# Loading the fifth attention pair ahead of the first weights, with another order of the attention-only stretch

### What does this kernel compute?

```python
q_d, k_d, v_d = means of q, k, v over 4 neighbouring positions      # (2, 8, 144, 64)
out_d = softmax(q_d @ k_d.T / 8) @ v_d                              # repeated 4 times along the sequence
mask = abs(pos[:, None] - pos[None, :]) < 4
out_local = softmax(where(mask, q @ k.T / 8, -1e9)) @ v             # 576 positions
x = (out_up + out_local) as (1152, 512)
h = x @ w_in                                                        # (512, 2048)
x = where(h > 0, h, exp(min(h, 0)) - 1) @ w_out                     # (2048, 512)
p = domain_probs / (sum(domain_probs) + 1e-9)
out = sum over e of p[:, e] * (relu(x @ w1[e]) @ w2[e])             # w1[e]: (512, 1024)
```

### What does the change do?

SyncE loads q of the first pair and leaves its k to ScalarE's queue. The fifth pair's q and k are issued ahead of the first two weight blocks, not behind them. The first pair's pooled qT is reduced from PSUM on VectorE, unscaled, rather than from ScalarE's scaled copy; the factor 1/8 moves into the scale of its exponential and its maxima (`pooled_scale`), and ScalarE's copy of qT for that pair waits for this reduction. The fills go from 9 and 5 matmuls to 8 and 3. The calls in each engine's list for the pairs that run alone stand in another order, and the opened groups too.

```diff
--- before.py
+++ after.py
@@ -87,7 +87,7 @@
 
 
 
-FILL_INPUTS, FILL_SUMS = 9, 5
+FILL_INPUTS, FILL_SUMS = 8, 3
 OUT_CREDIT, Y_CREDIT, DOWN2_CREDIT, UNIT_CREDIT = 2, len(MOE_BANKS), len(DOWN2_BANKS), PAIRS2
 
 
@@ -288,6 +288,10 @@
             return u % 2 if isinstance(u, int) and u < HALF_PAIRS else 0
 
 
+        def pooled_scale(u):
+
+            return (HD ** -0.5 if isinstance(u, int) and u == 0 else 1.0) / FACTOR ** 2
+
         def groups_before1(w):
             return GROUPS1 * w
 
@@ -301,10 +305,17 @@
 
         @block.sync
         def _(sp):
+            def load_q(u):
+                for h in range(2):
+                    sp.dma_start(q_in[held(u)][:, :, HD * h:HD * (h + 1)], q_pairs[u][:, :, h, :]).then_inc(q_loaded[held(u)], 16)
+
+            def load_k(u):
+                for h in range(2):
+                    sp.dma_start(k_in[held(u)][:, :, HD * h:HD * (h + 1)], k_pairs[u][:, :, h, :]).then_inc(k_loaded[held(u)], 16)
+
             def load_qk(u):
-                for src, dst, loaded in ((q_pairs[u], q_in[held(u)], q_loaded), (k_pairs[u], k_in[held(u)], k_loaded)):
-                    for h in range(2):
-                        sp.dma_start(dst[:, :, HD * h:HD * (h + 1)], src[:, :, h, :]).then_inc(loaded[held(u)], 16)
+                load_q(u)
+                load_k(u)
 
             def load_v(u):
                 sp.dma_start(v_in[held(u)], v_pooled[u]).then_inc(v_loaded[held(u)], 16)
@@ -337,7 +348,7 @@
                 sp.wait_ge(wb_lo_ready, FC * (w + 1))
                 sp.dma_start(wb_raw[:], source).then_inc(wb_loaded, 16)
 
-            load_qk(0)
+            load_q(0)
             load_qk(1)
             load_v(0)
             load_qk(2)
@@ -345,10 +356,10 @@
             load_qk(3)
             load_v(2)
             load_v(3)
+            qk_used(0)
+            load_qk(HALF_PAIRS)
             sp.dma_start(wa_raw[:], w_in_v[0]).then_inc(wa_loaded, 16)
             sp.dma_start(wb_raw[:], w_out_v[0]).then_inc(wb_loaded, 16)
-            qk_used(0)
-            load_qk(HALF_PAIRS)
             v_used(0)
             load_v(HALF_PAIRS)
             with sp.Fori(0, HALF_PAIRS - 1) as i:
@@ -771,60 +782,59 @@
             turn_k(0)
             fill(FILL_SUMS, 5)
             score(0, 0, ALONE)
-            pe.wait_ge(qT_copied, 1)
-            turn_q(1)
             pe.wait_ge(band_ready, 1)
             score(0, 1, ALONE)
             turn_k(1)
+            pe.wait_ge(qT_copied, 1)
+            turn_q(1)
             score(0, 2, ALONE)
+            turn_attn(0, 0, ALONE)
             score(1, 0, ALONE)
-            turn_attn(0, 0, ALONE)
             pe.wait_ge(qT_copied, 2)
             turn_q(2)
             score(1, 1, ALONE)
-            turn_attn(0, 1, ALONE)
             pe.wait_ge(attnT_p_copied, 2)
             turn_k(2)
+            turn_attn(0, 1, ALONE)
             turn_attn(0, 2, ALONE)
             score(1, 2, ALONE)
+            turn_attn(1, 0, ALONE)
             score(2, 0, ALONE)
             mix(0, ALONE)
-            turn_attn(1, 0, ALONE)
-            score(2, 1, ALONE)
             pe.wait_ge(qT_copied, 3)
             pe.wait_ge(attnT_copied, 3)
             turn_q(3)
+            score(2, 1, ALONE)
             pe.wait_ge(attnT_p_copied, 4)
             turn_k(3)
             turn_attn(1, 1, ALONE)
             score(2, 2, ALONE)
             turn_attn(1, 2, ALONE)
+            turn_attn(2, 0, ALONE)
             score(3, 0, ALONE)
-            turn_attn(2, 0, ALONE)
             mix(1, ALONE)
+            score(3, 1, ALONE)
             turn_attn(2, 1, ALONE)
-            score(3, 1, ALONE)
             score(3, 2, ALONE)
             turn_attn(2, 2, ALONE)
             turn_attn(3, 0, ALONE)
             mix(2, ALONE)
-            turn_attn(3, 1, ALONE)
             pe.wait_ge(exp_done, 3 * HALF_PAIRS)
             turn_q(HALF_PAIRS)
+            turn_attn(3, 1, ALONE)
             pe.wait_ge(attnT_p_copied, 2 * HALF_PAIRS)
             turn_k(HALF_PAIRS)
             turn_attn(3, 2, ALONE)
             pe.wait_ge(out_free, 6 + OUT_CREDIT)
-            open_groups(0, 0, 0, 3, 2)
+            open_groups(0, 0, 0, 2, 3)
             mix(3, ALONE)
-            open_groups(0, 0, 1, 2)
-            open_groups(0, 0, 0, 1)
-            open_groups(0, 0, 2, 2)
-            open_groups(0, 0, 1, 1)
-            open_groups(0, 0, 0, 0)
-            open_groups(0, 0, 1, 0, 3)
-            open_groups(0, 0, 2, 1, 0, 3)
-            open_groups(0, 0, 3, *range(OPEN[0]))
+            open_groups(0, 0, 0, 0, 1)
+            open_groups(0, 0, 1, 2, 1, 0)
+            open_groups(0, 0, 2, 2, 0, 1)
+            open_groups(0, 0, 1, 3)
+            open_groups(0, 0, 3, 0, 1)
+            open_groups(0, 0, 2, 3)
+            open_groups(0, 0, 3, 2, 3)
 
             mixed_block1(0, HALF_PAIRS)
             with pe.Fori(1, BLOCKS1) as i:
@@ -848,6 +858,8 @@
             def copy_qT(u, mode):
                 first = IN_BANKS[mode][0]
                 act.wait_ge(q_turned, u + 1)
+                if isinstance(u, int) and u == 0:
+                    act.wait_ge(qTs_ready, 1)
 
                 nc.scalar.activation(qT[slot(u)].rearrange("p (a n) -> p a n", a=2), psum[:, first:first + 2, 0:HALF], ACT.Copy,
                                      scale=HD ** -0.5).then_inc(qT_copied, 1)
@@ -858,7 +870,7 @@
                 act.wait_ge(max_ready, 3 * u + j + 1)
                 if mode == ALONE and u > 0:
                     act.wait_ge(attn_turned, 4 * (u - 1) + (1, 2, 4)[j])
-                out, width, scale = (attn_p, POOLED, 1.0 / FACTOR ** 2) if j == 0 else (attn, WIN, 1.0)
+                out, width, scale = (attn_p, POOLED, pooled_scale(u)) if j == 0 else (attn, WIN, 1.0)
                 c0, c1 = SPANS[j] if j else (0, NPQ)
                 for c in range(c0, c1):
                     stat = STATS[j].start + c - c0
@@ -1074,21 +1086,23 @@
                 act.wait_ge(wa_loaded, 16)
                 nc.scalar.copy(wa_hi[:, c, :], wa_raw[:, c, :]).then_inc(wa_hi_ready, 1)
 
+            for h in range(2):
+                act.dma_start(k_in[0][:, :, HD * h:HD * (h + 1)], k_pairs[0][:, :, h, :]).then_inc(k_loaded[0], 16)
             copy_qT(0, ALONE)
+            exponentiate(0, 0, ALONE)
             copy_qT(1, ALONE)
-            exponentiate(0, 0, ALONE)
             exponentiate(0, 1, ALONE)
             exponentiate(0, 2, ALONE)
+            copy_qT(2, ALONE)
             exponentiate(1, 0, ALONE)
-            copy_qT(2, ALONE)
+            exponentiate(1, 1, ALONE)
             copy_attnT(0, 1, ALONE)
-            exponentiate(1, 1, ALONE)
             copy_attnT(0, 2, ALONE)
             exponentiate(1, 2, ALONE)
+            exponentiate(2, 0, ALONE)
             copy_pooled(0, ALONE)
-            exponentiate(2, 0, ALONE)
+            copy_qT(3, ALONE)
             split_x(0, 0, 0)
-            copy_qT(3, ALONE)
             copy_attnT(1, 1, ALONE)
             exponentiate(2, 1, ALONE)
             copy_attnT(1, 2, ALONE)
@@ -1096,23 +1110,23 @@
             exponentiate(3, 0, ALONE)
             copy_pooled(1, ALONE)
             copy_attnT(2, 1, ALONE)
-            split_x(1, 0, 1)
             exponentiate(3, 1, ALONE)
             copy_attnT(2, 2, ALONE)
             exponentiate(3, 2, ALONE)
+            split_x(1, 0, 1)
             first_wa(0)
             copy_pooled(2, ALONE)
+            copy_qT(HALF_PAIRS, MIXED)
             copy_attnT(3, 1, ALONE)
-            copy_qT(HALF_PAIRS, MIXED)
-            split_x(2, 0, 2)
             copy_attnT(3, 2, ALONE)
             first_wa(1)
+            split_x(2, 0, 2)
             first_wa(2)
-            first_wa(3)
             copy_pooled(3, ALONE)
             split_wb(0, 0)
+            first_wa(3)
+            split_x(3, 0, 3)
             split_wb(0, 1)
-            split_x(3, 0, 3)
             split_wb(0, 2)
             split_wb(0, 3)
 
@@ -1175,13 +1189,12 @@
                 nc.vector.tensor_reduce(kTs[slot(u)], kT[slot(u)].rearrange("p (j r) -> p j r", r=FACTOR), X, ALU.add
                                         ).then_inc(kTs_ready, 1)
 
-            def take_first_kTs():
-
-                first = IN_BANKS[MIXED][1]
-                dve.wait_ge(k_turned, 1)
-                nc.vector.tensor_reduce(kTs[0].rearrange("p (a j) -> p a j", a=2),
+            def take_first_sums(first, turned, sums_, ready):
+
+                dve.wait_ge(turned, 1)
+                nc.vector.tensor_reduce(sums_[0][:, 0:POOLED].rearrange("p (a j) -> p a j", a=2),
                                         psum[:, first:first + 2, 0:HALF].rearrange("p a (j r) -> p a j r", r=FACTOR), X, ALU.add
-                                        ).then_inc(kTs_ready, 1)
+                                        ).then_inc(ready, 1)
 
             def take_qTs(u):
 
@@ -1202,7 +1215,7 @@
                                         X, ALU.max, negate=True).then_inc(max_ready if j else max_p_ready, 1)
                 if j == 0:
```

(38 more changed lines are left out.)

### What did one profiled run look like?

How to read it: one execution, slowest core, us unless ns; L and a number is a source line. 1 busy time by engine, 2 the same in 40 slices (tenths; PEclk the granted TensorE clock), 3 DMA queues, 4 the chain that set the end, 5 groups by cost and what they waited for, 6 DMA issues and landing times.

```text
span 648.9 us, 13048 instructions
## 1 busy us (share of the span) xinstructions
PE 639.9 (99%) x4746; PEld 593.5 (91%) x4746; DVE 345.6 (53%) x764; ACT 285.7 (44%) x778; POOL 322.5 (50%) x278
## 2 busy tenths in 40 slices
PE   8999999999999999999999999999999999999998
PEld 5789999999999999998898899899899899889986
DVE  5866454545457787764553454454355255265342
ACT  4878474747385685563133142152052152142210
POOL 3674535353498799889337138047055064160200
PEclk9999999999999999999999999999999999999999
DMA  9945424241113112303003002011011011010012
GB/s 187 246 99 146 127 80 126 80 104 65 66 66 130 65 66 71 124 1 116 16 2 130 0 25 105 0 65 65 0 65 65 0 65 65 1 66 1 1 49 97
DMA packets 51491, 46.13 MB, mean 71 GB/s; under 512 B 31616, under 2 KB 33920, under 8 KB 51456
## 3 DMA queue, kind: packets, MB, share of 16 engines
q1 hardware_dynamic: 51456, 45.67, 23.4%
HBM read 43.30 MB, written 2.36 MB: 70 GB/s over the span
## 4 chain that ended last, share of the span: by engine, by line
PE 94%; ACT 2%; DVE 2%; issue 0%; DVEq 0%; ACTq 0%
PE psum L513 16%; PE psum L515 16%; PE psum L514 16%; PE psum L585 11%; PE psum L587 11%; PE psum L589 11%; PE psum L655 2%; PE psum L654 2%; PE psum L653 2%; PE psum L505 1%; PE psum L431 1%; PE psum L445 1%; PE psum L499 1%; PE psum L460 1%; PE psum L389 1%; PE psum L480 1%
## 5 line engine op out<-in xcount | busy, mean ns | idle before, releaser
L1615 POOL TENSOR_TENSOR wb_lo<-wb_raw,wb_hi 128x512 fp32r<-128x512 f32 x64 | 81.7, 1292 | 183.1 <-ACT wb_hi L899 183.1
L1425 DVE SCALAR_TENSOR_TENSOR o_acc<-psum,gate_now,o_acc 128x512 f32<-128x512 f32 x72 | 54.0, 750 | 127.1 <-PE psum L515 127.0
L515 PE MATMUL psum<-wb_hi,h_lo 128*128 128x512 f32 x288 | 112.3, 390 | 0.0
L514 PE MATMUL psum<-wb_lo,h_hi 128*128 128x512 f32 x288 | 112.2, 390 | 0.0
L513 PE MATMUL psum<-wb_hi,h_hi 128*128 128x512 f32 x288 | 112.0, 389 | 0.0
L1009 ACT ACTIVATE h_hi<-psum 128x320 fp32r<-128x320 f32 (+1 forms) x128 | 52.4, 411 | 87.4 <-DVE psum L1397 40.3
L1615 POOL TENSOR_TENSOR wa_lo<-wa_raw,wa_hi 128x512 fp32r<-128x512 f32 x60 | 77.5, 1317 | 16.9 <-ACT wa_hi L940 16.9
L1015 ACT COPY sums<-psum 128x256 f32<-128x256 f32 (+1 forms) x32 | 12.8, 400 | 155.1 <-PE psum L589 155.1
L589 PE MATMUL psum<-x_hi,wa_lo 128*128 128x256 f32 (+2 forms) x228 | 67.4, 296 | 0.0
L587 PE MATMUL psum<-x_lo,wa_hi 128*128 128x256 f32 (+2 forms) x228 | 67.3, 295 | 0.0
L585 PE MATMUL psum<-x_hi,wa_hi 128*128 128x256 f32 (+2 forms) x228 | 67.2, 295 | 0.0
(11 more groups left out here) (194 smaller groups left out, 1680.8 us busy)
## 6 DMA issues: line engine op xcount, KB each, us to landing
wa_raw<-in_moe_w_in SPq DMA_DIRECT2D x8, 1024.0 KB, 5.5
wb_raw<-in_moe_w_out SPq DMA_DIRECT2D x8, 1024.0 KB, 5.1
wa_raw<-in_moe_w SPq DMA_DIRECT2D x8, 1024.0 KB, 4.9
wb_raw<-in_moe_w SPq DMA_DIRECT2D x8, 1024.0 KB, 5.0
out<-o_acc SPq DMA_DIRECT2D x9, 256.0 KB, 2.0
q_in<-in_q SPq DMA_DIRECT2D x10, 144.0 KB, 4.6
k_in<-in_k SPq DMA_DIRECT2D x10, 144.0 KB, 4.6
v_in<-in_v SPq DMA_DIRECT2D x5, 288.0 KB
```

The costliest lines, as they stand in the source:

```text
L514: nc.tensor.matmul(bank_cols, w_hi(n), x_lo_(n), start=False, stop=False)
L515: last = nc.tensor.matmul(bank_cols, w_lo(n), x_hi_(n), start=False, stop=(n == chunks - 1))
L1425: nc.vector.scalar_tensor_tensor(o_acc[:, m, :], psum[:, DOWN2_BANKS[(MT * half + m) % 2], :], gate_now[:, m:m + 1], o_acc[:, m, :], ALU.m ...
L1615: nc.gpsimd.tensor_tensor(lo[:, c, :], raw[:, c, :], hi[:, c, :].bitcast(F32), ALU.subtract).then_inc(lo_ready, 1)
```

### How long did it take before?

| what | value |
|---|---|
| time before, median of 3 runs (lowest, highest) | 649.85 us (649.79, 650.88) |
| the profiled execution: its own time, its span | 650.72 us, 648.9 us |
| TensorE busy over the span | 639.9 us (99%) |
| ScalarE, VectorE, GpSimd busy | 285.7, 345.6, 322.5 us |
| first fill, first turn of q, first score matmul start | 1.20, 5.02, 8.41 us |
| loads of q for the first pair: from issue to landing | 2.7 us (median) |
| last exponential of the fourth pair ends | 38.10 us |
| first cast of the first weights (wa_hi) starts on ScalarE | 37.98 us |
| first matmul with weights starts | 40.73 us |
| first score of the fifth pair starts (after the opened groups) | 49.30 us |

### Faster or slower?

The edit hardly moved the run time (-0.43%).

| kernel | median (lowest, highest), runs | ratio to the kernel before, 95% interval |
|---|---|---|
| before | 650.04 us (649.79, 650.89), 6 | |
| after | 647.38 us (647.27, 647.84), 6 | 0.9957 [0.9944, 0.997] |

The change takes 0.43% off, 2.7 us between the medians (the interval of the ratio allows 2.0 to 3.6 us of 650.04). The profiled execution after took 647.40 us. Its span is 645.6 us, 3.3 us under that before; the profiled execution before was one of the longer ones of its kernel, 650.72 us.

The account below looks back on a forecast made before the run. TensorE is full from 49.3 us on, so the prediction counted how much earlier the fifth pair's score starts: 1.1 us from the start plus 1.2 us from gaps, 2.3 us, giving 647.6 us, range 646.1 to 649.7 us.

Parts of the forecast that it names:

- The sum: Up to the fifth pair's first score: 1.1 us for the opening plus 1.2 us of TensorE's idle time, 2.3 us.
- The gaps: TensorE's short waits between 10 and 40 us, 3.6 us idle: another call order wins about a third, 1.2 us.
- The start: Chain into the first score: one fill (0.45 us) and ScalarE's qT copy (0.76 us) go; 1.1 us counted.
- The weights: First weight block lands near 33 us, not 30, behind 576 KB of q and k; should cost nothing.
- The way to a slower end: In-order engine lists: late operations ahead of urgent ones, waits of 0.5 to 1 us, 651.3 us; slower chance 0.08.

### Why was the prediction right, and where it was wrong?

**The time.** 647.6 us was forecast and 647.38 measured, in the range and on the side forecast. The sum was 1.1 us for the start and 1.2 us for the order. Its total is good by luck: its two terms aren't, one was nearly nothing and the other twice its size, and their errors cancelled.

**The main cause is the order of the calls in the engines' lists together with the early loads of the fifth pair's q and k.** With both of them and the old start (9 and 5 fills, k behind q in SyncE's queue, the pooled qT from ScalarE's copy) the kernel took 647.70 us, 0.9955 of the kernel before [0.9939, 0.9972], against 0.9957 for the whole change. The new order alone, with the loads where they were, took 648.95 us, a ratio of 0.9978 [0.9968, 0.9987], about 1.4 us. The early loads alone took 650.79 us, 1.000. So the loads are worth 1.25 us in the new order (648.95 less 647.70; 1.5 us by the ratios) and nothing in the old one. With the new start it is about the same: the whole change without the early loads took 648.68 us, 1.1 to 1.3 us more than with them (1.0 by the ratios).

**The gaps: the right mechanism, forecast at half its size.** The prediction counted 1.2 us, a third of the 3.6 us that TensorE stood idle between 10 and 40 us. With the order and the loads alone the idle time of these stretches fell to 1.9 us. The way from the first score to the fifth pair's shrank from 40.9 to 38.4 us, 2.5 us. From the first score to the fifth pair's TensorE stood idle for 3.7 us before and 1.9 us now. So half of the idle time went, not a third, and that is 1.9 of the 2.5 us. The other 0.7 us went from the time that the profile counts as busy (37.2 us before, 36.5 now, for the same work), and no wait in the trace says why. The idle time went where the pooled scores of the later pairs had waited for VectorE's sums and for ScalarE's exponentials (1.1, 0.7 and 0.4 us): in the new order none of them waits. The gaps belonged to no engine that was full (VectorE was busy for 8.2 to 9.0 us of each 10), only to the places in the lists, and the forecast had seen that without drawing the size from it.

**The start: the step that failed.** The prediction took one fill (0.45 us) and ScalarE's copy (0.76 us) off the chain and counted 1.1 us of the time. In the two traces the first score came 0.90 us sooner, but with the start alone (8 and 3 fills, k in ScalarE's queue, the pooled qT reduced straight from PSUM) the kernel took 650.39 us, a ratio of 0.9999 [0.999, 1.0009], and with the start taken out of the kernel after it took 647.70 us against 647.60 and 647.38 with it (not timed side by side; by the ratios, 0.9955 and 0.9957, there is no difference). The start is worth 0.3 us at most, at the edge of what can be measured. Nearly half of the 0.90 us wasn't its doing: with the start taken out again the first score came at 8.00 us and not at the 8.41 of the kernel before, with the same instructions ahead of it, as TensorE's rate rose sooner in that trace (q's six transposes took 0.66 us, not 1.02). Between 8.00 and 7.51 us are 0.49 us, and 0.36 us of them arrive at the fifth pair's score. These things stand against the 1.1 us; what each took of the time was not measured:

- *q landed later.* The forecast made the fill depend on q having landed by 4.8 us; it landed at 5.00 us. With k in ScalarE's queue beside it, q took 3.4 us from issue to landing and not 2.7, and k 3.9 and not 3.0. With k back in SyncE's queue q took 2.8 us. The Trainium skill ("DMA: Bandwidth & Descriptors", the section "Queues, rings and completion order") says that each DMA engine takes turns between the queues that have work for it; the two loads that slow each other down agree with it.
- *TensorE's rate rises at its own moment.* In the trace before, the six transposes of q took 1.02 us and those of k 0.66 us: the rise lay between. Work pulled ahead of it is done at half the rate. In the kernel after with k in SyncE's queue again, q was turned at 4.59 us, 0.5 us sooner, and both turns took 1.17 us; the first score was at 7.68 us all the same.
- *ScalarE's copy of qT came later.* It now waits for VectorE's reduction, and with it its table load (`ACT_TABLE_LOAD`, which stands ahead of ScalarE's first copy). Before, and after:

```profile
0.75 1.28 ACT L852 ACT_TABLE_LOAD   x1 [0.75 <-PEq L1754]
...
6.78 1.28 ACT L864 ACT_TABLE_LOAD   x1 [6.78 <-DVE qTs L1195]
8.07 0.65 ACT L864 ACTIVATE qT<-psum 128x576 f32<-128x576 f32 x1
```

  Before, the load ran while everyone waited for data. Now it stands between the reduction and the copy. The added wait moved it, not the load of k in ScalarE's queue: with k back in SyncE's queue it still ran at 6.72 us, and with the start taken out at 0.74 us. The copy ends at 8.72 us, and TensorE's first banded score starts 0.25 us late behind it. The Trainium skill ("ScalarE: Activation LUTs", the section "What ACT_TABLE_LOAD costs") gives about 1283 ns for the load; the trace agrees with 1.28 us.

**The weights.** The forecast was that weights 3 us later cost nothing. Right: the first block landed at 33.9 us (31.0 before) and was first cast at 34.98 us, 1.1 us later, and with the early loads alone the time was 650.79 us, against 650.79 us of the kernel before beside it. What the forecast left out was the other side of the same move. It asked only what the loads that were put off would cost, not what the loads that were brought forward were for. In the old order the last half of the fifth pair's k was issued at 29.5 us and landed at 37.4 us, and TensorE reached it at 38.9 us: there was 1.5 us to spare. The new order reaches it at 35.8 us and would have waited. That is the term that the sum lacked: the early loads were put at nothing, and they are worth 1.0 to 1.5 us of the change.

**The way to a slower end.** The forecast's rival was an urgent call behind a late one, at 0.5 to 1 us a time. Two new waits of 0.5 us are there, both for VectorE's sum of the outputs, and the longest wait for GpSimd's normalisation is 0.7 us, where it was 0.5 us. They are smaller than what went.

### What carries over to other kernels?

Before an order is made tighter, look at how much each load it reaches has to spare: here a load had 1.5 us to spare and the new order came 3.0 us sooner to it, and 1.25 of some 3 us of gain would have been lost without moving loads that were worth nothing by themselves. A part that brings nothing alone, and a part that brings something alone, have to be tried in the other's presence too. And do not add the parts of an opening as if they were work at a steady rate: a transfer that gets company, a table load that loses its idle place, and matmuls pulled ahead of the clock's rise can each give back a few tenths of a microsecond.

### What did the runs show of the hardware?

- The moment of TensorE's rise isn't fixed by the instructions. With the same opening instructions the six transposes of q, at about 5.1 us, took 0.69 us in the kernel after and 1.19 us in the same kernel with the fifth pair's loads put back, and the twelve scores 0.95 and 1.71 us. The Trainium skill ("TensorE: Matmul & The Clock Gate", the section "Part 1: The HAM clock gate") says of the number of slow matmuls at the start that it is "run-variable"; these traces agree. The kernel before, too, has times from 649.7 to 651.3 us, but no trace shows how much of that is the rise.
- The row of the granted clock doesn't show it in the opening. It says 1.00 in the stretch in which the scores took 1.71 us (the start alone, 8 to 9 us):

```profile
8.00:9.00 1.00, 1.00 (x7) 0.52 (x7) 0.78 (x2) 0.99 (x2) 0.00 (x0) 1.00 0.91 172
```

  At 38 to 44 us of the new order alone it says 0.50, and the same kind of transposes take 1.19 us, as in the slow openings. In an opening the length of a known instruction is the better witness.
- A wait can cost more than its length: 1.60 us for one load, with TensorE busy for 0.46 of 2 us, was followed by 6 us at the 1.2 GHz level, and that execution took 652.16 us where the median of its kernel is 648.95. It is the only trace with such a fall.
- A load queued behind 2 MB of weights took 9.2 us from issue to landing, and 3.3 to 4.2 us ahead of them (the fifth pair's q, two loads of 144 KB).
